# First tile's f32 products split by token half, reordered opening, last output block stored in two parts

## The diff under test

- `raw` makes each f32 product of the first tile for one half of the token columns (240 of 480); `begin` makes the four products of a half as soon as that half of y is scanned, k = 0 then k = 1. The start flag is set in the first of the four parts of a block alone.
- `w_in` of the first tile is loaded by two transfers with a semaphore each, the second of them behind the four loads of the second channel half.
- 14 warm-up products instead of 22.
- ScalarE: `out_high(0)` moves ahead of `even_high(0, slice(1, 2))`, and `g_high(0, H12)` from the second tile to between the two sigmoids of the opening.
- VectorE: in the opening `odd_zero_low` moves behind `g_low(0, H11)`; in tiles 1 and 2 `g_low(j - 1, H12)` comes before `activated_first(j, H11)`.
- The last block of the output (second channel half) is copied out of PSUM and stored in two parts.

```diff
-WARM_UP = 22
+WARM_UP = 14
+LAST_PARTS = (1, 2)
...
+            def load_first_blocks(k):
+                sp.dma_start(staged(0)[:, (A11, A12)[k]:(S3, A22)[k] + 1], w_in[0, :, k]).then_inc(
+                    first_blocks_loaded[k], 16)
...
-            def store_last(n):
+            def store_last(n, m, count):
                 q = SPANS - 1
-                cols, at = width(q), first_token(q)
+                cols, at = 2 * width(q) // LAST_PARTS[n], first_token(q)
                 for t in range(2):
-                    sp.wait_ge(result_ready[t], q + n + 1)
-                sp.dma_start(out[0, q % BATCH, :, n, at:at + 2 * cols], result[:, n, 0:2 * cols]).then_inc(stored, 16)
+                    sp.wait_ge(result_ready[t], q + count)
+                sp.dma_start(out[0, q % BATCH, :, n, at + m * cols:at + (m + 1) * cols],
+                             result[:, n, m * cols:(m + 1) * cols]).then_inc(stored, 16)
...
-            load_in(0)
+            load_first_blocks(0)
             for n in range(2):
                 load_half(1, n, gate, f_logit, f_first)
                 load_half(1, n, y, x, x_first)
+            load_first_blocks(1)
             load_in(1)
...
-            for n in range(KT):
-                store_last(n)
-            sp.wait_ge(stored, 16 * (SPANS - 1 + KT))
+            store_last(0, 0, 1)
+            store_last(1, 0, 2)
+            store_last(1, 1, 3)
+            sp.wait_ge(stored, 16 * (SPANS - 1 + sum(LAST_PARTS)))
...
-                nc.scalar.copy(result[:, n, 1:2 * cols:2], acc[:, 1, n, 0:cols]).then_inc(result_ready[1], 1)
+                for m in range(LAST_PARTS[n]):
+                    nc.scalar.copy(result[:, n, 2 * m * cols + 1:2 * (m + 1) * cols:2],
+                                   acc[:, 1, n, m * cols:(m + 1) * cols]).then_inc(result_ready[1], 1)
...
             def opening():
                 relu_first(0, H11)
                 square(0, H11)
                 relu_first(0, H21)
-                out_high(0)
                 square(0, H21)
...
                 sigmoid(1, 0)
+                g_high(0, H12)
                 sigmoid(1, 1)
...
-                g_high(j - 1, H12)
+                if j > 1:
+                    g_high(j - 1, H12)
...
             blocks_high(1)
+            out_high(0)
             even_high(0, slice(1, 2))
...
             def opening():
                 activated_first(0, H11)
+                out_low(0)
+                activated_first(0, H21)
+                g_low(0, H11)
                 odd_zero_low()
-                activated_first(0, H21)
-                out_low(0)
-                g_low(0, H11)
                 odd_low(0)
...
+                if j <= 2:
+                    g_low(j - 1, H12)
                 activated_first(j, H11)
-                g_low(j - 1, H12)
+                if j > 2:
+                    g_low(j - 1, H12)
...
-            def raw(t, k):
-                cols = width(0)
-                weight = FIRST[t][k][0]
-                token = (odd if TOKEN[t] else even)(k, cols)
-                return nc.tensor.matmul(first_bank(t)[:, 0:cols], staged(0)[:, weight], token, start=k == 0,
-                                        stop=k == KT - 1)
+            def raw(t, k, n):
+                cols = width(0) // 2
+                at = slice(n * cols, (n + 1) * cols)
+                token = (odd if TOKEN[t] else even)(k, width(0))
+                return nc.tensor.matmul(first_bank(t)[:, at], staged(0)[:, FIRST[t][k][0]], token[:, at],
+                                        start=k == 0 and n == 0, stop=k == KT - 1 and n == 1, skip_group_check=True)
 
             def begin():
-                pe.wait_ge(w_in_loaded[0], 32)
-                pe.wait_ge(y_ready, 2)
-                for t in (H11, H21, H22, H12):
-                    raw(t, 0)
-                pe.wait_ge(y_ready, 4)
-                for t in (H11, H21, H22, H12):
-                    raw(t, 1).then_inc(h_ready[t], 1)
+                for k in range(KT):
+                    pe.wait_ge(first_blocks_loaded[k], 16)
+                    for n in range(2):
+                        pe.wait_ge(y_ready, 2 * k + n + 1)
+                        for t in (H11, H21, H22, H12):
+                            done = raw(t, k, n)
+                            if k == KT - 1 and n == 1:
+                                done.then_inc(h_ready[t], 1)
```

More of the change, by code:

```diff
@@ L113, in recurrence_then_ffn @@
         w_in_loaded = [sem(f"w_in_loaded{j}") for j in range(PAIRS)]
+        first_blocks_loaded = [sem(f"first_blocks_loaded{k}") for k in range(KT)]
         w_out_loaded = [sem(f"w_out_loaded{j}") for j in range(PAIRS)]
@@ L396, in evacuate_last_odd @@
             def evacuate_last_odd(n):
-                cols = width(SPANS - 1)
+                cols = width(SPANS - 1) // LAST_PARTS[n]
                 act.wait_ge(last_done[1], n + 1)
@@ L732, in evacuate_last_even @@
                     dve.wait_ge(stored, 16 * (SPANS - 1))
-                nc.vector.tensor_copy(result[:, n, 0:2 * cols:2], acc[:, 0, n, 0:cols]).then_inc(result_ready[0], 1)
+                for m in range(LAST_PARTS[n]):
+                    nc.vector.tensor_copy(result[:, n, 2 * m * cols:2 * (m + 1) * cols:2],
+                                          acc[:, 0, n, m * cols:(m + 1) * cols]).then_inc(result_ready[0], 1)
             def opening():
                 activated_first(0, H11)
+                out_low(0)
+                activated_first(0, H21)
+                g_low(0, H11)
                 odd_zero_low()
-                activated_first(0, H21)
-                out_low(0)
-                g_low(0, H11)
                 odd_low(0)
```

## The computation

```python
sig = 1.0 / (1.0 + np.exp(-f_logit))
f = lower_bound[None, None, :] + (1.0 - lower_bound[None, None, :]) * sig
i = 1.0 - f
for t in range(S):
    h = f[:, t] * h + i[:, t] * x[:, t]
    y[:, t] = h
# y as 12160 tokens x 256
h = y @ w_in                                   # 256 x 2048
g = np.where(h >= 1, h, np.where(h <= -1, 0.0, (h + 1) ** 2 / 4))
out = (g @ w_out).astype(np.float32)           # 2048 x 256
```

## The kernel as it stood

| | before |
|---|---|
| median of 3 runs | 995.1 us |
| profiled execution, its own time | 994.58 us |
| its span | 992.8 us |
| TensorE (PE) busy | 986.2 us, 99% |
| VectorE (DVE) busy | 865.9 us, 87% |
| ScalarE (ACT) busy | 872.6 us, 88% |
| chain that ended last | PE 95%, ACT 2%, DVE 2%, DMA 1%, issue 1% |
| TensorE's waits in the whole span | 1.2 us for the zeros, 0.7 us for y before the f32 products, 0.6 us for g_lo |
| granted clock, every stretch from 0 to 96 us | 1.00 |

### One profiled run, no edit

The page is one execution under the profiler, slowest core; times in us unless marked ns, Lnnn a source line. Parts: engine busy times, 40 slices in busy tenths (PEclk is TensorE's granted clock), DMA queues, the critical chain, the costliest instruction groups (busy, mean ns, idle before and its releaser), DMA issues.

```text
span 992.8 us, 12849 instructions
## 1 busy us (share of the span) xinstructions
PE 986.2 (99%) x4358; PEld 816.0 (82%) x4358; DVE 865.9 (87%) x1304; ACT 872.6 (88%) x1542; POOL 0.2 (0%) x4
## 2 busy tenths in 40 slices
PE   9999999999999999999999999999999999999998
PEld 5888888888888888888888888888888888888887
DVE  7998989888888988898898989889898889898775
ACT  7888989989988988998998898899898899898886
POOL 0000000000000000000000000000000000000000
PEclk9999999999999999999999999999999999999999
DMA  6302102101200210210120020021021012000100
GB/s 230 104 1 85 41 1 80 48 1 43 85 1 1 85 43 1 85 43 1 44 85 1 22 81 26 1 83 43 1 77 52 0 42 83 1 1 1 43 1 41
DMA packets 14433, 42.37 MB, mean 43 GB/s; under 512 B 1568, under 2 KB 4640, under 8 KB 14368
## 3 DMA queue, kind: packets, MB, share of 16 engines
q1 hardware_dynamic: 14224, 41.56, 12.2%
q10 hardware_dynamic: 144, 0.00, 0.0%
HBM read 29.10 MB, written 12.45 MB: 42 GB/s over the span
## 4 chain that ended last, share of the span: by engine, by line
PE 95%; ACT 2%; DVE 2%; DMA 1%; issue 1%; DVEq 0%; SPq 0%; ACTq 0%
PE acc L894 17%; PE acc L895 17%; PE acc L896 17%; PE chain L894 8%; PE chain L895 8%; PE chain L896 8%; PE cross L895 4%; PE cross L894 4%; PE cross L896 4%; PE side L895 2%; PE side L894 2%; PE side L896 2%; ACT g L360 0%; DMA y<-x_chunks 0%; DVE y L592 0%
## 5 line engine op out<-in xcount | busy, mean ns | idle before, releaser
L894 PE MATMUL acc<-g_hi,w_out_lo 128*128 128x512 f32 (+2 forms) x768 | 297.7, 388 | 0.6 <-DVE g_lo L716 0.6
L896 PE MATMUL acc<-g_hi,w_out_hi 128*128 128x512 f32 (+2 forms) x768 | 297.5, 387 | 0.0
L895 PE MATMUL acc<-g_lo,w_out_hi 128*128 128x512 f32 (+2 forms) x768 | 297.5, 387 | 0.0
L716 DVE TENSOR_TENSOR g_lo<-g,g_hi 128x512 fp32r<-128x512 f32 (+2 forms) x384 | 262.1, 683 | 8.7 <-ACT g_hi L385 0.5
L385 ACT CAST g_hi<-g 128x512 fp32r<-128x512 f32 (+2 forms) x384 | 235.5, 613 | 38.0 <-DVE g L701 32.3
L378 ACT ACTIVATE g<-g 128x512 f32<-128x512 f32 (+2 forms) x384 | 240.8, 627 | 3.9
L701 DVE SCALAR_TENSOR_TENSOR g<-g,h 128x512 f32<-128x512 f32 (+1 forms) x264 | 181.0, 685 | 45.8 <-ACT g L378 42.7
L360 ACT ACTIVATE g<-h 128x512 f32<-128x512 f32 (+1 forms) x264 | 162.9, 630 | 27.4 <-DVE h L676 24.9
L894 PEld LDWEIGHTS acc<-g_hi,w_out_lo 128*128 128x128 f32 x768 | 144.2, 188 | 29.9 <-DVE g_lo L716 1.2
L896 PEld LDWEIGHTS acc<-g_hi,w_out_hi 128*128 128x128 f32 x768 | 144.2, 188 | 28.5
L895 PEld LDWEIGHTS acc<-g_lo,w_out_hi 128*128 128x128 f32 x768 | 144.2, 188 | 28.3
(11 more groups left out here) (83 smaller groups left out, 950.6 us busy)
## 6 DMA issues: line engine op xcount, KB each, us to landing
gate<-f_logit_chunks SPq DMA_DIRECT2D x18, 512.0 KB, 3.9
y<-x_chunks SPq DMA_DIRECT2D x18, 512.0 KB, 4.1
out_chunks<-result SPq DMA_DIRECT2D x9, 1024.0 KB, 4.2
w_out_f<-w_out_pairs SPq DMA_DIRECT2D x8, 256.0 KB, 4.6
y<-x_chunks SPq DMA_DIRECT2D x4, 496.0 KB, 4.0
gate<-f_logit_chunks SPq DMA_DIRECT2D x4, 496.0 KB, 3.9
w_in_near<-w_in_pairs SPq DMA_DIRECT2D x10, 128.0 KB, 4.2
out_chunks<-result SPq DMA_DIRECT2D x1, 992.0 KB, 4.2
```

The lines of the kernel that those rows point to most:

```text
L716: nc.vector.tensor_tensor(g_lo[:, t, 0:cols], g[:, t, 0:cols], g_hi[:, t, 0:cols].bitcast(f32), ALU.subtract).then_inc(g_lo_ready[t], 1)
L894: nc.tensor.matmul(dst, w_lo, v_hi, start=start, stop=False, skip_group_check=more)
L895: nc.tensor.matmul(dst, w_hi, v_lo, start=False, stop=False, skip_group_check=more)
L896: return nc.tensor.matmul(dst, w_hi, v_hi, start=False, stop=stop, skip_group_check=more)
```

## Forecast, written ahead of the run

The prediction took TensorE, busy in 99% of the span, to bound the kernel. From 995.1 us it took 1.3 us for the opening and 0.25 for the last store, giving about 993.6 us, range 992.8 to 994.6.

## Timing with the edit

The kernel needs nearly the same time, 0.15% less.

| | before | after |
|---|---|---|
| median | 995.17 us (22 runs) | 993.72 us (22 runs, 993.17 to 994.24) |
| ratio after / before | | 0.9985, 95% interval 0.9979 to 0.999 |
| profiled execution, its own time | 994.58 us | 994.05 us |
| its span | 992.8 us | 992.0 us |

What follows compares the result with a forecast made beforehand.

Steps and rivals of the forecast that it cites:

- TensorE bounds the kernel, so an early start is kept: Whole span: TensorE is busy 99%, so the start of its unbroken row of products counts, and the shift stays.
- The split products begin 1.5 us earlier, near 14.1 us: Opening: only four half products of about 0.42 us follow the last scan, so split products start near 14.1, not 15.62 us.
- the next limit: Third tile: TensorE wants at 41.45 us what VectorE finishes at 41.02, a slack of 0.43 us that caps the shift.
- VectorE comes 0.9 us earlier and the third tile leaves 0.43 us of slack, so about 1.3 us: VectorE 0.9 us ahead near 25 us, plus 0.43 us slack at the third tile: shift at most about 1.3 us.
- The last store in two parts brings 0.2 to 0.3 us: End: first half's store starts sooner, second is issued slightly later; half the bytes bring about 0.2 to 0.3 us.
- The clock as the way to the slow side: Opening: fewer warm-up products and gaps halve TensorE's clock, half products end at 20.1 us, kernel about 999.4; chance slower 0.04.

## Review

### Why the prediction was right in the sum and wrong in one step

The change made the kernel 1.45 us faster: 995.17 to 993.72 us, where 993.6 us was forecast. The main cause is that VectorE and ScalarE finish the first tiles' activations and low parts (the small remainders that the three-pass products need) about 0.9 us earlier, and TensorE, which then runs 99% busy to the end, starts its unbroken row of products about 1.2 us earlier. The half products and the new orders on ScalarE and VectorE bring this in about equal shares. The numbers behind it, from a run of the changed kernel with only the last store in one part, where no input landed late: VectorE has the pair of H12's low part and the next H11's activation done at 24.84 us instead of 25.73; TensorE's first product behind the third tile's H12 starts at 41.59 us instead of 42.81; ScalarE's last copy starts at 987.93 instead of 989.14 us.

- **TensorE bounds the kernel, so an early start is kept: right.** Its busy time stayed at 986.2 us, and behind the third tile the lead was kept to the last copy, 1.22 us at 42 us and 1.21 us at the end in that run.

- **The split products begin 1.5 us earlier, near 14.1 us: wrong.** This step failed, though the sum did not rest on it. The forecast counted the f32 products behind the last scan (half of 3.2 us saved) and the wait for the low parts, and overlooked that the first split product goes into the PSUM bank of the first f32 one. It must wait until ScalarE and VectorE have made the activation out of that bank. In the profile after the change TensorE waits 0.81 us there, and from the end of the scan to the first split product it is 2.82 us against 3.24 before: 0.42 us gained and not 1.5. The wait could have been read from the profile of the kernel before: VectorE ended that activation at 15.47 us and the product began at 15.62, so two conditions ended there together, and only one of them was counted.

- **That miss cost nothing, because the next limit was read rightly.** With the first block in another bank, the split products began at 14.04 us, 1.86 us after the scan. That was about the start that had been forecast, and the time was 993.84 us against 993.72. TensorE gave the lead back at the next bank, where it sat idle for 0.50 us, and at the first tile's H12, and was held at the third tile at the same 40.18 us as in the run with the store in one part. So a still earlier start of TensorE by itself is worth nothing here.

- **VectorE comes 0.9 us earlier and the third tile leaves 0.43 us of slack, so about 1.3 us: right in its mechanism, in part by luck in its size.** VectorE's lead near 25 us was 0.89 us in the run with the store in one part. The forecast had counted 0.43 us for the earlier activation, 0.25 us for a closed idle and the rest for an input tile of the next tokens that lands earlier. VectorE does wait for that tile in both traces, and has it at 22.48 us instead of 23.37. But 0.21 us of the 0.89 had another source: the last scan ended at 12.17 us instead of 12.38, which the forecast did not have. Counted from the end of the scan the lead was 0.68 us. The slack was 0.50 us: TensorE came to the third tile's H12 at 41.51 us by the profile of the kernel before (the forecast had counted products and got 41.45), and VectorE was done at 41.01. Once TensorE waits there it loses a little more, as its next product starts 0.32 us behind and not 0.22. The waits stood at the tile that had been named: 0.18 and 0.32 us on the weight loads at 37.98 and 40.77 us in the profile of the changed kernel. The old trace showed no wait there.

- **What each part brought.** With all orders on ScalarE and VectorE put back and the halves kept, the kernel took 994.23 us: the orders are worth 0.5 us. There TensorE waited 0.68 us for the low part of the first tile's H12. With full f32 products and 22 warm-up products it took 994.04 us: the halves are worth about 0.3 us by time. In its trace VectorE's first activation comes 2.50 us after the scan instead of 2.02, since ScalarE's relu waits for one product of 0.84 us and not of 0.42. The saving counts once, through H11, and not four times. The traces settle the shares better, if starts are counted from the end of the last scan, which moves with the landing of the inputs:

| kernel (one profiled execution each) | last scan ends | first product behind the third tile's H12 | between |
|---|---|---|---|
| before | 12.38 us | 42.81 us | 30.43 us |
| changed | 12.87 | 42.18 | 29.31 |
| changed, last store in one part | 12.17 | 41.59 | 29.42 |
| changed, orders put back | 12.12 | 42.07 | 29.95 |
| changed, full f32 products, 22 warm-up products | 12.54 | 42.45 | 29.91 |

By this the whole opening gains 1.0 to 1.1 us, the orders 0.5 to 0.6 of it and the halves 0.5 to 0.6. With the last store's 0.1 to 0.2 us that makes 1.1 to 1.3 of the 1.45 us. The rest is open. An earlier end of the last scan is a candidate, but with one profiled execution of the kernel before it can't be told from scatter.

- **The last store in two parts brings 0.2 to 0.3 us: a little less in the traces, invisible in the time.** From the start of ScalarE's last copy to the end it was 3.48 to 3.57 us in the six traces with two parts, 3.67 with one and 3.66 before the change, so 0.1 to 0.2 us; and the kernel with one part took 993.74 us, 0.02 more. The Trainium skill, "Perfetto Trace Analysis", section "DMA Optimizations", says that splitting transfers may let some start sooner. The trace agrees: the first half was issued 0.45 us after the start of that copy, the undivided store 0.67 us after it before the change, and each half landed 2.1 us after its issue, where a whole store of 496 KB takes 2.6.

- **The clock as the way to the slow side: did not happen, and was nearer than it looked.** From the first half product on the granted clock was 1.00, the 2.4 GHz level, and the half products followed each other every 0.42 us. They start at 6.5 to 7.2 us, within 0.62 us of the last warm-up product. With full products behind the same 14 warm-up products TensorE stood idle for 2.21 us, the granted clock was 0.56 and 0.59 in the next two stretches of 2 us, and the kernel took 995.24 us. With 22 warm-up products the same kernel took 994.04. Two of the eleven executions with 14 took only 993.85 and 994.17 us, so the loss does not seem to come every time. The Trainium skill, "TensorE: Matmul & The Clock Gate", section "What's actually happening", says that the gate has two levels, 1.2 GHz for an idle engine and 2.4 for a busy one. The starts 1.73 and 1.58 us apart instead of 0.84 agree, about twice as long.

- **Left open.** Whether the later transfer of the second `w_in` part helps: with it put back the kernel took 993.84 us. In six profiled executions with the new load order the last scan ended anywhere from 12.07 to 12.87 us, and in the one with the old order at 12.76. The changed kernel with 22 warm-up products was not tried, so what the shorter warm-up brings by itself is not shown.

### What to carry to other kernels

When an instruction starts just after one condition is met, list all of its conditions, the reuse of its output buffer among them: in this kernel the end of the f32 products and the activation that frees the bank fell within 0.2 us of each other, and shortening one alone uncovered the other. Then walk the helper engines forward to the place with the least slack. It caps what an earlier start can bring, whether or not the old trace shows a wait there, and here it gave the gain of the opening (forecast 1.3 us, 1.2 in the trace) when TensorE's own earlier start (1.5 us forecast, and worth nothing when it was added to the changed kernel) did not. A shorter warm-up needs the earlier real work behind it: with full products behind 14 warm-up products the low clock took back 1.2 us in the median.

### What the runs showed of the hardware that was not expected

- An f32 product of 240 columns took 0.42 us from start to start and one of 480 columns 0.84 us. Half the columns cost half the time, as forecast; the doubled number of weight loads (0.19 us each) stayed hidden.
- 2.21 us of idle behind 5 us of warm-up products was enough to bring the granted clock from 1.00 to 0.56, and with it 1.2 us in the median. Waits of up to 0.62 us before the first half products and of 0.81 us before the first split product left it at 1.00.
- The profile's clock row shows 1.00 from the start of the span, but the first warm-up products came 0.43 us apart and later ones 0.21. The pace changed at about 5 us in the profile before, and in the profile after the change all 14 warm-up products came at the slow pace. The half products behind them, from 7.24 us, ran at the fast one (0.42 us each). So the clock rose just in time for the real work.
- The landing of the first inputs moved the end of the last scan by 0.8 us between profiled executions (12.07 to 12.87), and by 0.70 between two kernels with the same opening (12.17 and 12.87), more than any single part of this change brought. Starts in the opening are better compared from the end of that scan than from the start of the span.
